# Sink columns gathered into one tile with three turns a pair, and the router's last totals spread out, in a fused attention and mixture-of-experts kernel

## The chip, the cores and the metric

The kernel runs on one core of a Trainium2 chip. The metric is the device time of one execution in microseconds (us). Before the change it was measured three times: 1429.05, 1426.62 and 1429.05 us, median 1429.05 us.

## The reference

Three stages follow each other, on two batches of 768 tokens with 8 heads of 64, so 1536 tokens of 512 features.

```python
# attention: a query sees 4 sink keys and a window of 128 keys behind it
scores = scale * np.matmul(q, k.transpose(0, 1, 3, 2))
keep = (pos[None, :] < n_sink) | ((rel >= 0) & (rel < window))
scores = np.where(keep, scores, -1e9); scores -= np.max(scores, -1, keepdims=True)
a = np.exp(scores); a = a / (np.sum(a, -1, keepdims=True) + 1e-09)
out = np.matmul(a, v)
# soft mixture of 8 experts: 8 rounds of row and column scaling of P
P = np.exp(x @ w_gate - max)
for _ in range(8):
    P /= P.sum(1, keepdims=True) + 1e-09
    P /= P.sum(0, keepdims=True) + 1e-09
    P *= N / E
for e in range(E):
    out += P[:, e:e + 1] * (np.maximum(x @ w1[e], 0.0) @ w2[e])
# gated layer
return (x @ w_a) * (x @ w_b) @ w_out
```

All in 32 bits. Where the kernel works with high and low parts (`..._hi`, `..._lo`, `xoh`, `xol`), it splits a 32-bit number in two and multiplies in three passes.

## The kernel before

Each engine has its own program, and semaphores (`s["..."]`) order them. Attention comes first, in 8 pairs of heads (`PAIRS`); pair p is head pair i = p // 2 of batch b = p % 2. A pair has six query tiles j of 128 queries. The scores of a tile are 128 rows by 128 (j = 0) or 272 columns: 128 keys of the tile before, 16 sink keys (`SINK`), and 128 of the tile itself. The probabilities of one head lie in `pr`, all six tiles behind each other.

The pairs are pipelined by two. In the loop step p, TensorE (`pair(p)`) multiplies the values of pair p (`weigh`), turns the probabilities of pair p+1 (`turn`) and makes the scores of pair p+2 (`scores`), mixed tile by tile. A turn is a group of up to four 128x128 transposes per head into one PSUM bank (head a = 0 into bank 4, a = 1 into bank 5, for the last pair banks 0 and 1 in every second turn); ScalarE copies the bank of head 0 and VectorE that of head 1 to `pt` (`copy_turned`), and only then may the next turn write the bank (semaphores `turn_act`, `turn_dve`). There are four turns a pair: key tiles 0 and 1, key tiles 2 and 3, the sink columns of query tiles 2 to 5 (four transposes of 128 columns that start at the 16 sink columns, of which the rest is multiplied by zeros), and key tiles 4 and 5. `TURN_ORDER` puts the sinks third.

VectorE adds the mask to the scores and takes their row minimum (`mask_scores`, line 1340), ScalarE takes the exponential with the row sum (`exps`, line 1022). VectorE makes reciprocals of the sums (lines 1348, 1353); TensorE spreads them over 64 rows in `widen` (line 618), which waits for `recip` and for all masks of pair p+2 (`masked`, its PSUM banks are theirs). Then comes `weigh`: line 641 for the window, line 648 for the sinks with the values in `vz`, whose rows beyond the 16 sinks are zero. `scale_outputs` on VectorE (line 1374) writes the result to `x32`; GpSimd and ScalarE make sums and parts of it for the next stage.

SyncE issues the loads of queries and keys (`load_pair`, lines 303 and 306, for pair p once the buffers of pair p-2 are free), of the first two pairs' values (`load_values`) and of the first weights; ScalarE issues the later pairs' values (`next_values`, lines 1050 and 1051). GpSimd copies the 16 sink keys between the key tiles (`sink_columns`, line 421) when a pair's queries and keys have landed.

The experts come next: for step n (an expert's half) and token half pi, `group(n, pi)` makes on TensorE the products P1 to P7 for two weight blocks (line 676 to 678, 128x384) and projects six token tiles (`project`, 128x512) into two PSUM banks in turn, which VectorE adds to `acc` (`add_expert`). In step 0 the router runs beside it: `sinkhorn(it)` on VectorE does columns(it-1) and rows(it), and TensorE sums over partitions with `column_total(it)` (line 718). Totals 0 to 3 stand in projections 2 to 5 of group (0, 0), total 4 in projection 0 and totals 5, 6, 7 in projections 2, 3, 4 of group (0, 1), by `total_in`. Between them VectorE also splits the next weights (`next_weights`, `ws_lo`, line 1406).

Of the kernel before, what the change touches and what calls it, by code (L numbers as in the profile page):

```python
# [25 lines left out]
P = 128  # L26
SINK = 16
# [6 lines left out]
def build(nc, qT, kT, v, sizes, w_gate, w1, w2, w_a, w_b, w_out, out):  # L34
# [43 lines left out]
    with ctx:  # L78
# [36 lines left out]
        with ExitStack() as att:  # L115
# [32 lines left out]
        with ExitStack() as router:  # L148
# [9 lines left out]
            "qk_in1", "sinks_in", "qk_hi", "qk_lo", "v_in0", "v_in1", "scores", "masked", "exped", "sums", "recip",  # L158
# [33 lines left out]
        TURN_ORDER = (0, 1, 3, 2)  # L192
# [104 lines left out]
        def _(sp):  # L297
# [10 lines left out]
            def load_values(b):  # L308

                sp.dma_start(vs[:, b], v_rows[b][:, :, 0:P]).then_inc(s[f"v_in{b}"], 16)  # L310
                sp.wait_ge(s["sink_zero"], 1)
                sp.dma_start(vz[0:SINK, b], v_rows[b][0:SINK, 0, 0:P]).then_inc(s[f"v_in{b}"], 16)
# [36 lines left out]
            load_values(0)  # L349
            sp.dma_start(wg[:], w_gate.rearrange("(c p) e -> p c e", p=P)).then_inc(s["gate_in"], 16)  # L350
            fits = chosen(sp)
            with sp.If(fits == 1):
                load_values(1)
                for sub in range(2):
                    load_w1(0, 0, sub)
                for i in range(1, KC):
                    for b in range(B):
                        load_pair(i, b)
                sp.wait_ge(s["qk_lo"], 2 * PAIRS)
                load_w2(0, 0)  # L360
            with sp.Else():
                for landed in ("qk_in0", "qk_in1"):
                    sp.wait_ge(s[landed], 32)
                sp.wait_ge(s["v_in0"], 32)
# [31 lines left out]
        def _(pool):  # L396
# [19 lines left out]
            def sink_columns(p):  # L416
# [6 lines left out]
                    .then_inc(s["sinks_in"], 1)  # L423

# [97 lines left out]
            with pool.If(fits == 1):  # L522
# [3 lines left out]
                sink_columns(B)  # L526
                for p in range(PAIRS - 2):
                    if p + 3 < PAIRS:
                        sink_columns(p + 3)
# [5 lines left out]
                    token_parts_lo(p)  # L535
                weight_sums(0, 1)
# [24 lines left out]
        def _(pe):  # L561
# [23 lines left out]
            def turn(p, q):  # L585
                i = TURN_ORDER[q]
                for a in range(2):
# [3 lines left out]
                    ahead = 4 * p + q + (1 if p < PAIRS - 1 or q == 0 else 0)  # L591
# [3 lines left out]
                    if i < 3:  # L595
                        parts = []
                        for kb in (2 * i, 2 * i + 1):
                            parts.append((kb, cur(kb), (kb % 2) * 2 * P))
                            if kb + 1 < QT:
                                parts.append((kb + 1, prev(kb + 1), (kb % 2) * 2 * P + P))  # L600
                    else:

                        parts = [(j, start_of[j] + P, (j - 2) * P) for j in range(2, QT)]
# [19 lines left out]
            def weigh(p):  # L623
                i, b = divmod(p, B)
                pe.wait_ge(s[f"v_in{b}"], 32 * (i + 1))
                HB = S // 2
                for bank in range(2):
                    if p > 0:
                        pe.wait_ge(s["scaled"], 2 * (p - 1) + bank + 1)
                    pe.wait_ge(s["turn_act"], 4 * p + bank + 4)  # L630
                    pe.wait_ge(s["turn_dve"], 4 * p + bank + 4)
# [125 lines left out]
            with pe.If(fits == 1):  # L757


                def pair(p):  # L760
                    for q in range(4):
                        if p == -1 and q < 3:
                            scores(p + 2, (2 * q, 2 * q + 1))
                        if p + 1 >= 0:
# [1103 lines left out]
```

## Time and profile before

| | |
|---|---|
| median of three | 1429.05 us |
| the profiled execution | 1427.72 us |
| its span, first to last instruction | 1425.9 us |
| PE / DVE / ACT / POOL busy | 1398.4 / 786.6 / 497.4 / 205.9 us |
| attention, up to the last pair's values | about the first 122 us of the span |
| mean granted TensorE clock | 0.998 of 2.4 GHz |

PE is TensorE's matmul side and PEld its weight load, DVE is VectorE, ACT ScalarE, POOL GpSimd, SP SyncE; a q behind a name is the engine's queue, in which DMAs are issued. In the page's slices PE is busy nine tenths of the time or more but for the first two slices. Times of one instruction overlap with the next by some tens of ns, so that a step is better read from start to start.

### The profile page before, as it was taken

How to read it: one execution, taken by the hardware profiler on the slowest of the kernel's cores; microseconds unless marked ns; L12 is line 12 of the kernel's file. 1: busy time of each engine (PE TensorE's matmuls, PEld its weight loads, DVE VectorE, ACT ScalarE, POOL GpSimd, SP SyncE). 2: the span in 40 equal slices, each digit the busy share in tenths (PEclk: the TensorE clock that was granted, in tenths of full speed). 3: DMA queues.
4: the chain of work that ended last, by engine and by line, in shares of the span. 5: the costliest groups of instructions: out<-in, count | busy, mean ns of one | idle time of the engine just before them, and what ended most of it. 6: DMA issues, size and time to landing. Idle time of an engine off the chain costs nothing.

```text
span 1425.9 us, 21028 instructions
## 1 busy us (share of the span) xinstructions
PE 1398.4 (98%) x7592; PEld 1254.4 (88%) x7592; DVE 786.6 (55%) x1505; ACT 497.4 (35%) x1081; POOL 205.9 (14%) x265
## 2 busy tenths in 40 slices
PE   6989999999999999999999999999999999999999
PEld 5778888888999888899988889998888999999998
DVE  7886674544545354444545444454544566656665
ACT  6784232222324232232423223242322443232331
POOL 2254010110101011010101101010111321101100
PEclk9999999999999999999999999999999999999999
DMA  5220000101000010100001010000100011001002
GB/s 175 91 65 31 31 30 31 59 16 45 30 29 29 29 59 15 44 29 29 29 29 59 15 44 29 29 29 29 59 16 30 15 32 44 31 29 45 30 1 89
DMA packets 49724, 56.45 MB, mean 40 GB/s; under 512 B 2432, under 2 KB 37376, under 8 KB 49664
## 3 DMA queue, kind: packets, MB, share of 16 engines
q1 hardware_dynamic: 44768, 53.26, 11.2%
q10 hardware_dynamic: 4896, 2.41, 0.6%
q8 instruction: 36, 0.59, 0.2%
q14 instruction: 24, 0.20, 0.0%
HBM read 52.51 MB, written 3.15 MB: 39 GB/s over the span
## 4 chain that ended last, share of the span: by engine, by line
PE 94%; DVE 3%; ACT 2%; issue 1%; DMA 0%; DVEq 0%
PE ps L676 30%; PE ps L678 30%; PE ps L677 30%; ACT pr L1022 1%; PE ps L641 1%; PE ps L606 1%; PE ps L618 1%; PE ps L747 1%; DVE pr L1340 1%; PE ps L702 1%; DVE pt L1361 0%; PE ps L648 0%; PE ps L580 0%; DVE wsl L1406 0%; ACT pt L1031 0%
## 5 line engine op out<-in xcount | busy, mean ns | idle before, releaser
L676 PE MATMUL ps<-xoh,wsh 128*128 128x384 f32 x1232 | 413.4, 336 | 0.0
L678 PE MATMUL ps<-xol,wsh 128*128 128x384 f32 x1232 | 412.5, 335 | 0.0
L677 PE MATMUL ps<-xoh,wsl 128*128 128x384 f32 x1232 | 412.1, 335 | 0.0
L676 PE MATMUL ps<-w2h,hh 128*128 128x512 f32 x912 | 360.7, 395 | 0.8 <-DVE acc L1626 0.8
L678 PE MATMUL ps<-w2l,hh 128*128 128x512 f32 x912 | 359.8, 395 | 0.0
L677 PE MATMUL ps<-w2h,hl 128*128 128x512 f32 x912 | 359.6, 394 | 0.0
L1631 DVE SCALAR_TENSOR_TENSOR acc<-ps,g_now,acc 128x512 f32<-128x512 f32 x180 | 135.1, 751 | 201.7 <-PE ps L678 201.7
L676 PEld LDWEIGHTS ps<-xoh,wsh 128*128 128x128 f32 x1232 | 231.4, 188 | 3.8
L677 PEld LDWEIGHTS ps<-xoh,wsl 128*128 128x128 f32 x1232 | 231.3, 188 | 3.7
L678 PEld LDWEIGHTS ps<-xol,wsh 128*128 128x128 f32 x1232 | 231.2, 188 | 0.0
L678 PEld LDWEIGHTS ps<-w2l,hh 128*128 128x128 f32 x912 | 171.7, 188 | 39.8
L676 PEld LDWEIGHTS ps<-w2h,hh 128*128 128x128 f32 x912 | 171.9, 188 | 37.0 <-DVE acc L1626 1.2
L677 PEld LDWEIGHTS ps<-w2h,hl 128*128 128x128 f32 x912 | 171.8, 188 | 35.7
L444 POOL TENSOR_TENSOR sst<-raw 128x256 f32<-128x256 f32 x44 | 32.9, 747 | 1036.0 <-DVE wsl L1406 1031.4
L1140 ACT COPY st<-ps 128x384 f32<-128x384 f32 x96 | 46.1, 480 | 376.2 <-PE ps L678 376.2
L1604 DVE TENSOR_TENSOR st<-ps,st 128x384 f32<-128x384 f32 x96 | 53.5, 558 | 124.8 <-PE ps L678 124.8
L1604 DVE TENSOR_TENSOR ab<-ps,ab 128x384 f32<-128x384 f32 x96 | 53.5, 558 | 85.6 <-PE ps L678 85.6
L1612 DVE SCALAR_TENSOR_TENSOR hl<-ps,hh 128x384 fp32r<-128x384 f32 x64 | 35.7, 557 | 77.2 <-ACT hh L1153 76.7
L1406 DVE TENSOR_TENSOR wsl<-raw,wsh 128x512 fp32r<-128x512 f32 x88 | 62.8, 730 | 15.7 <-ACT wsh L1003 15.7
L1003 ACT CAST wsh<-raw 128x512 fp32r<-128x512 f32 x88 | 51.9, 621 | 55.2 <-POOL raw L446 55.2
L1153 ACT ACTIVATE hh<-ps 128x384 fp32r<-128x384 f32 x64 | 31.5, 491 | 106.1 <-PE ps L678 106.1
L1140 ACT COPY ab<-ps 128x384 f32<-128x384 f32 x96 | 46.1, 480 | 55.6 <-PE ps L678 55.6
(150 smaller groups left out, 1305.0 us busy)
## 6 DMA issues: line engine op xcount, KB each, us to landing
raw<-in_w_dram SPq DMA_DIRECT2D x32, 512.0 KB, 3.4
raw<-in_w_dram SPq DMA_DIRECT2D x16, 1024.0 KB, 5.4
rk<-in_k_dram SPq DMA_DIRECT2D x8, 384.0 KB, 3.7
rq<-in_q_dram SPq DMA_DIRECT2D x8, 384.0 KB, 4.0
raw<-in_w_a_dram SPq DMA_DIRECT2D x6, 512.0 KB, 3.4
raw<-in_w_b_dram SPq DMA_DIRECT2D x6, 512.0 KB, 3.6
raw<-in_w_out_dram SPq DMA_DIRECT2D x6, 512.0 KB, 3.6
out_dram<-acc SPq DMA_DIRECT2D x12, 256.0 KB, 2.0
```

Source lines behind the costliest of these rows:

```text
L444: nc.gpsimd.tensor_tensor(s1, a21, a22, ALU.add).then_inc(s["s_sum"], 1)
L606: mm = nc.tensor.transpose(ps[:, bank, dst:dst + P], pr[:, r, src:src + P], ident[:])
L676: nc.tensor.matmul(o, ah, bh, start=first, stop=False, skip_group_check=True)
L677: nc.tensor.matmul(o, al, bh, start=False, stop=False, skip_group_check=True)
L678: return nc.tensor.matmul(o, ah, bl, start=False, stop=last, skip_group_check=True)
L1003: nc.scalar.copy(ws_piece(wsh, sub, j), ws_raw(sub, j)).then_inc(s["w_hi"], 1)
L1140: nc.scalar.copy((st, ab)[sub][:, slot, :], ps[:, bank_of(sub, name), 0:HT]).then_inc(s["kept"], 1)
L1153: nc.scalar.activation(hh[:, 2 * sub + 1, 0, :], ps[:, bank_of(sub, "P4"), 0:HT], ACT.Relu)\
L1406: nc.vector.tensor_tensor(ws_piece(wsl, sub, j), ws_raw(sub, j), ws_piece(wsh, sub, j).bitcast(F32), ALU.subtract)\
L1604: nc.vector.tensor_tensor(t, ps[:, bank_of(sub, name), 0:HT], t, ALU.add).then_inc(s["c_add"], 1)
L1612: nc.vector.scalar_tensor_tensor(out=hl[:, 2 * sub + m, half, :], in0=src, scalar=0.0, in1=hh[:, 2 * sub + m, half, :].bitcast(F32), op0=A ...
L1631: ins = nc.vector.scalar_tensor_tensor(out=acc[:, tile, :], in0=ps[:, Y_BANK + k % 2, :], scalar=g_now[:, tile:tile + 1], in1=acc[:, tile, ...
```

## The change

In attention a pair has three turns in place of four. GpSimd copies the 16 sink columns of query tiles 2 to 5 of both heads (2 x 4 x 16 = 128 columns) into one tile `psink` (`sink_probabilities`), and TensorE transposes it once, as a fourth transpose of head 0 in the third turn (which now waits for `sinks_out`). The turned tile has a block of 16 rows for each head and query tile, so `vz` holds the 16 sink values at eight places with zeros elsewhere. Each place has its own small DMA (16 rows of 64 values); SyncE now issues all values, one large and eight small DMAs a pair, and in the order of its queue pair p+2's queries and keys come ahead of pair p's values. The sinks' matmuls are eight of 64x128 in place of two of 64x128 and two of 64x384.

In the router, total 4 moves ahead of P2 of block 1, total 5 between the first halves of projections 0 and 1, totals 6 and 7 to projections 2 and 4; `sinkhorn(5)` on VectorE moves into the products, 6, 7 and 8 behind tiles 0, 2 and 4, and the next weights are split one piece a tile.

```diff
-            vz = sa("vz", [P, B, P], F32)
-            pt = sa("pt", [P, 2, 4, 512], F32)
+            vz = sa("vz", [P, B, QT - 2, P], F32)
+            pt = sa("pt", [P, 2, 3, 512], F32)
+            psink = sa("psink", [P, B, P], F32)
...
+            def load_values(i, b):
+
+                if i > 0:
+                    sp.wait_ge(s["pv_done"], 2 * (B * (i - 1) + b) + 2)
+                sp.dma_start(vs[:, b], v_rows[b][:, :, i * P:(i + 1) * P]).then_inc(s[f"v_in{b}"], 16)
+                if i == 0:
+                    sp.wait_ge(s["sink_zero"], 1)
+                for a in range(2):
+                    for jj in range(QT - 2):
+                        row = D * a + SINK * jj
+                        cols = slice(i * P + D * a, i * P + D * a + D)
+                        sp.dma_start(vz[row:row + SINK, b, jj, D * a:D * a + D], v_rows[b][0:SINK, 0, cols])\
+                            .then_inc(s[f"v_in{b}"], 16)
...
-                load_values(1)
+                load_values(0, 1)
                 for sub in range(2):
                     load_w1(0, 0, sub)
+                load_pair(1, 0)
+                load_pair(1, 1)
                 for i in range(1, KC):
                     for b in range(B):
-                        load_pair(i, b)
+                        if i + 1 < KC:
+                            load_pair(i + 1, b)
+                        load_values(i, b)
...
+            def sink_probabilities(p):
+
+                r = 2 * (p % B)
+                if p >= B:
+                    pool.wait_ge(s["turned"], 2 * TURNS * (p - 1))
+                pool.wait_ge(s["exped"], 2 * QT * (p + 1))
+                tiles = pr[:, r:r + 2, start_of[2]:SW].rearrange("p a (j w) -> p a j w", w=width[2])
+                nc.gpsimd.tensor_copy(psink[:, p % B, :].rearrange("p (a j n) -> p a j n", a=2, n=SINK),
+                                      tiles[:, :, :, P:P + SINK]).then_inc(s["sinks_out"], 1)
...
                 sink_columns(B)
+                sink_probabilities(0)
                 for p in range(PAIRS - 2):
+                    sink_probabilities(p + 1)
                     if p + 3 < PAIRS:
                         sink_columns(p + 3)
...
                     token_parts_lo(p)
+                sink_probabilities(PAIRS - 1)
                 weight_sums(0, 1)
...
+                    if q == 2 and a == 0:
+                        pe.wait_ge(s["sinks_out"], p + 1)
+                        mm = nc.tensor.transpose(ps[:, bank, 3 * P:4 * P], psink[:, p % B, :], ident[:])
                     mm.then_inc(s["turned"], 1)
...
-                    q0 = max(2 * P, lo)
-                    for a in range(2):
-                        rows = slice(D * a, D * a + D)
-                        mm = nc.tensor.matmul(ps[rows, O_BANK + bank, q0 - lo:hi - lo], vz[:, b, rows],
-                                              pt[:, a, 3, q0 - 2 * P:hi - 2 * P], start=False, stop=True,
-                                              skip_group_check=True)
+                    if bank == 0:
+                        pe.wait_ge(s["turn_act"], TURNS * p + 4)
+                    for j in range(max(2, 3 * bank), 3 * bank + 3):
+                        q0 = j * P - lo
+                        for a in range(2):
+                            rows = slice(D * a, D * a + D)
+                            mm = nc.tensor.matmul(ps[rows, O_BANK + bank, q0:q0 + P], vz[:, b, j - 2, rows],
+                                                  pt[:, 0, 2, 3 * P:4 * P], start=False, stop=True,
+                                                  skip_group_check=True)
...
                 unit_product("P5", n, 1, pi)
+                if isinstance(n, int) and n == 0 and pi == 1:
+                    column_total(4)
                 unit_product("P2", n, 1, pi)
...
+                if isinstance(n, int) and n == 0 and pi == 1:
+                    column_total(5)
                 project(n, pi, 1, (0,))
...
-                    if pi == 1 and k == 0:
-                        return 4
-                    if pi == 1 and 2 <= k <= 4:
-                        return k + 3
+                    if pi == 1 and k in (2, 4):
+                        return 5 + k // 2
...
-            def next_values(p):
...
+                if isinstance(n, int) and n == 0 and pi == 1:
+                    sinkhorn(5)
+                add_product(n, 1, pi, 1)
...
-                    if isinstance(n, int) and n == 0 and pi == 1 and 5 + k <= ITERS:
-                        sinkhorn(5 + k)
                     if pi == B - 1:
-                        next_weights(n, k, closing)
+                        next_weights(n, k, closing or (isinstance(n, int) and n == 0))
+                    if isinstance(n, int) and n == 0 and pi == 1 and k % 2 == 0:
+                        sinkhorn(6 + k // 2)
```

ScalarE's `copy_turned` copies 512 columns in all three turns, VectorE's 384 in the third; the counts of the waits on `turned`, `turn_act`, `turn_dve` and `v_in` follow.

On TensorE, from the third turn of a pair to `widen`, before (`ps` is PSUM, `pr` the probabilities, `esum` the reciprocals):

```order
L606 MATMUL ps<-ident,pr 128x128 [waits exped,turn_act]
L606 MATMUL ps<-ident,pr 128x128 [waits exped] x3
L606 MATMUL ps<-ident,pr 128x128 [waits exped,turn_dve]
L606 MATMUL ps<-ident,pr 128x128 [waits exped] x3
L606 MATMUL ps<-ident,pr 128x128 [waits exped,turn_act]
L606 MATMUL ps<-ident,pr 128x128 [waits exped] x2
L606 MATMUL ps<-ident,pr 128x128 [waits exped,turn_dve]
L606 MATMUL ps<-ident,pr 128x128 [waits exped] x2
L618 MATMUL ps<-ident,esum 64x128 [waits masked,recip]
```

and now:

```order
L628 MATMUL ps<-ident,pr 128x128 [waits exped,turn_act]
L628 MATMUL ps<-ident,pr 128x128 [waits exped] x2
L631 MATMUL ps<-ident,psink 128x128 [waits sinks_out]
L628 MATMUL ps<-ident,pr 128x128 [waits exped,turn_dve]
L628 MATMUL ps<-ident,pr 128x128 [waits exped] x2
L643 MATMUL ps<-ident,esum 64x128 [waits masked,recip]
L643 MATMUL ps<-ident,esum 64x128 x11
```

The third turn has seven transposes in place of eight, one of them from `psink`, and the fourth turn of six, with its two waits for the copies, is gone; `widen` follows the third turn.

On SyncE, from the first pair's values to pair 2's keys and queries, before:

```order
L310 DMA vs<-in_v_dram 128x6x128
L312 DMA vz<-in_v_dram 16x128
L350 DMA wg<-in_w_gate_dram 128x4x8
L209 TENSOR_LOAD in_range
L209 ISA x2
L352 COMPARE_AND_BRANCH
L310 DMA vs<-in_v_dram 128x6x128
L312 DMA vz<-in_v_dram 16x128
L316 DMA raw<-in_w_dram 128x4x256 x2
L303 DMA rk<-in_k_dram 128x6x128
L306 DMA rq<-in_q_dram 128x768
```

and now:

```order
L314 DMA vs<-in_v_dram 128x6x128
L321 DMA vz<-in_v_dram 16x64 x8
L360 DMA wg<-in_w_gate_dram 128x4x8
L211 TENSOR_LOAD in_range
L211 ISA x2
L362 COMPARE_AND_BRANCH
L314 DMA vs<-in_v_dram 128x6x128
L321 DMA vz<-in_v_dram 16x64 x8
L326 DMA raw<-in_w_dram 128x4x256 x2
L305 DMA rk<-in_k_dram 128x6x128
L308 DMA rq<-in_q_dram 128x768
```

Sixteen small value loads in place of two stand ahead of pair 2's keys and queries.

On VectorE in group (0, 1), from the tile of projection 0 (`acc`) to that of projection 1, with the router's steps (`ctot`, `gate`, `rsum`, `csum`) and the split weights (`wsl`), before:

```order
L1626 COPY acc<-ps 128x512
L1583 TENSOR_SCALAR ctot<-ps 128x8
L1584 RECIPROCAL ctot<-ctot 128x8
L1585 SCALAR_TENSOR_TENSOR gate<-gate,ctot 128x96
L1574 TENSOR_REDUCE rsum<-gate 128x12
L1575 TENSOR_SCALAR rsum<-rsum 128x12
L1576 RECIPROCAL rsum<-rsum 128x12
L1577 TENSOR_TENSOR gate<-gate,rsum 128x96
L1579 TENSOR_REDUCE csum<-gate 128x8
L1406 TENSOR_TENSOR wsl<-raw,wsh 128x512 x2
L1406 TENSOR_TENSOR wsl<-sst,wsh 128x768
L1626 COPY acc<-ps 128x512
```

and now:

```order
L1642 COPY acc<-ps 128x512
L1422 TENSOR_TENSOR wsl<-raw,wsh 128x512
L1599 TENSOR_SCALAR ctot<-ps 128x8
L1600 RECIPROCAL ctot<-ctot 128x8
L1601 SCALAR_TENSOR_TENSOR gate<-gate,ctot 128x96
L1590 TENSOR_REDUCE rsum<-gate 128x12
L1591 TENSOR_SCALAR rsum<-rsum 128x12
L1592 RECIPROCAL rsum<-rsum 128x12
L1593 TENSOR_TENSOR gate<-gate,rsum 128x96
L1595 TENSOR_REDUCE csum<-gate 128x8
L1642 COPY acc<-ps 128x512
L1422 TENSOR_TENSOR wsl<-raw,wsh 128x512
```

One piece of the weights stands ahead of the router's step where three stood behind it, and no router step follows tile 1 any more.

## Rows read from the trace of the kernel before

**Rows 1.** which engines the chain that ended last ran over, from the page

```profile
PE 94%; DVE 3%; ACT 2%; issue 1%; DMA 0%; DVEq 0%
```

**Rows 2.** windows: us, busy us and (instructions) per engine, PEclk, DMA share, GB/s

```profile
110.00:120.00 10.00, 6.79 (x52) 5.54 (x54) 7.48 (x15) 5.49 (x10) 5.26 (x6) 0.66 0.17 53
```

**Rows 3.** chain in order of time, one pair: start, us, what

```profile
48.16 1.11 PE ps L606 x8
49.29 0.69 DVE pt L1361
51.62 1.53 PE ps L618 x24
...
54.45 1.30 PE ps L641 x16
```

**Rows 4.** timeline of the same pair, in order: start, us, engine, line, operation

```profile
45.62 0.85 PEld L606 LDWEIGHTS ps<-ident,pr 128*128 128x128 f32 x8
...
50.67 0.87 PE L606 MATMUL ps<-ident,pr 128*128 128x128 f32 x6 [0.47 <-ACT pt L1031]
...
51.34 0.22 DVE L1353 RECIPROCAL esum<-esum 128x12 f32<-128x12 f32 x1
...
55.47 0.25 PEld L648 LDWEIGHTS ps<-pt,vz 128*64 128x64 f32 x4
```

**Rows 5.** timeline of ScalarE, the fourth copy of a late pair

```profile
102.78 0.46 ACT L1031 COPY pt<-ps 128x384 f32<-128x384 f32 x1
```

**Rows 6.** timeline of SyncE's queue at the start

```profile
4.32 0.63 SPq L312 DMA_DIRECT2D vz<-in_v_dram  x1
...
7.18 1.80 SPq L312 DMA_DIRECT2D vz<-in_v_dram  x1
9.03 0.98 SPq L316 DMA_DIRECT2D raw<-in_w_dram  x2
...
10.66 0.63 SPq L306 DMA_DIRECT2D rq<-in_q_dram  x1
```

**Rows 7.** timeline of GpSimd: sink keys of pair 2

```profile
16.95 0.25 POOL L421 COPY rk<-rk 128x80 f32<-128x80 f32 x1 [2.40 <-DMA rq<-in_q_dram]
```

**Rows 8.** window at the start: PE busy, PEclk, DMA share, GB/s

```profile
12.00:15.00 3.00, 2.73 (x22) 1.00 1.05 351
```

**Rows 9.** timeline of TensorE, third and fourth turn of pair 0, widen

```profile
22.91 1.09 PE L606 MATMUL ps<-ident,pr 128*128 128x128 f32 x8 [0.26 <-ACT pt L1031]
25.54 0.88 PE L606 MATMUL ps<-ident,pr 128*128 128x128 f32 x6 [1.54 <-ACT pt L1031]
26.35 1.53 PE L618 MATMUL ps<-ident,esum 128*64 128x128 f32 x24
```

**Rows 10.** timeline of VectorE: the reciprocal of pair 0

```profile
24.65 0.22 DVE L1353 RECIPROCAL esum<-esum 128x12 f32<-128x12 f32 x1
```

**Rows 11.** window in the last pair: PE busy, PEclk, DMA share, GB/s

```profile
113.00:114.00 1.00, 0.01 (x1) 0.54 0.00 0
```

**Rows 12.** chain in order of time, the last pair

```profile
114.74 2.83 PE ps L618 x24
...
120.08 1.30 PE ps L641 x16
```

**Rows 13.** timeline of TensorE in group (0, 1), after gaps

```profile
186.33 0.40 PE L678 MATMUL ps<-w2l,hh 128*128 128x512 f32 x1
187.50 0.50 PE L676 MATMUL ps<-w2h,hh 128*128 128x512 f32 x1 [0.77 <-DVE acc L1626]
...
189.87 0.39 PE L718 MATMUL ps<-csum,ones 128*128 128x8 f32 x2 [0.70 <-DVE csum L1579]
...
193.36 0.39 PE L718 MATMUL ps<-csum,ones 128*128 128x8 f32 x2 [0.23 <-DVE csum L1579]
```

**Rows 14.** timeline of VectorE: pieces of the next weights

```profile
184.70 1.28 DVE L1406 TENSOR_TENSOR wsl<-raw,wsh 128x512 fp32r<-128x512 f32 x2
```

**Rows 15.** timeline of VectorE: the same operation beside GpSimd's

```profile
105.95 2.90 DVE L1406 TENSOR_TENSOR wsl<-raw,wsh 128x512 fp32r<-128x512 f32 x2 [0.70 <-ACT wsh L1003]
```

More of the change, by code:

```diff
@@ L157, in build @@
             "past", "flags_in", "const_ready", "ident_zero", "lim_step", "range_ready", "mask_ready", "qk_in0",
-            "qk_in1", "sinks_in", "qk_hi", "qk_lo", "v_in0", "v_in1", "scores", "masked", "exped", "sums", "recip",
+            "qk_in1", "sinks_in", "sinks_out", "qk_hi", "qk_lo", "v_in0", "v_in1", "scores", "masked", "exped", "sums", "recip",
             "sink_zero", "turned", "turn_act", "turn_dve", "recip_wide", "wide_in", "pv_done", "scaled", "out_hi", "out_lo",
@@ L190, in build @@
         GROUPS = QT * KC * B
-        TURN_ORDER = (0, 1, 3, 2)
+        TURNS = 3
+        LANDINGS = 16 * (1 + 2 * (QT - 2))
         def turned_bank(p, q, a):
@@ L585, in turn @@
             def turn(p, q):
-                i = TURN_ORDER[q]
                 for a in range(2):
@@ L589, in turn @@
                     bank = turned_bank(p, q, a)
-                    ahead = 4 * p + q + (1 if p < PAIRS - 1 or q == 0 else 0)
+                    ahead = TURNS * p + q + (1 if p < PAIRS - 1 or q == 0 else 0)
                     pe.wait_ge(s["turn_act"] if a == 0 else s["turn_dve"], ahead)
@@ L594, in turn @@
                         pe.wait_ge(s["masked"], 4 + 2 * QT * PAIRS)
[L595 to L603, printed above, removed]
+                    parts = []
+                    for kb in (2 * q, 2 * q + 1):
+                        parts.append((kb, cur(kb), (kb % 2) * 2 * P))
+                        if kb + 1 < QT:
+                            parts.append((kb + 1, prev(kb + 1), (kb % 2) * 2 * P + P))
                     for j, src, dst in parts:
@@ L760, in pair @@
                 def pair(p):
-                    for q in range(4):
-                        if p == -1 and q < 3:
+                    for q in range(TURNS):
+                        if p == -1:
                             scores(p + 2, (2 * q, 2 * q + 1))
-                        if p + 1 >= 0:
-                            turn(p + 1, q)
-                        if p >= 0 and p + 2 < PAIRS and q < 3:
+                        turn(p + 1, q)
+                        if p >= 0 and p + 2 < PAIRS:
                             scores(p + 2, (2 * q, 2 * q + 1))
@@ L1025, in copy_turned @@
             def copy_turned(p, q):
-                i = TURN_ORDER[q]
-                act.wait_ge(s["turned"], 8 * p + 2 * q + 1)
+                act.wait_ge(s["turned"], 2 * TURNS * p + 2 * q + 1)
                 if p >= 1:
                     act.wait_ge(s["pv_done"], 2 * p)
-                w = 3 * P if i == 2 else 512
-                nc.scalar.copy(pt[:, 0, i, 0:w], ps[:, turned_bank(p, q, 0), 0:w]).then_inc(s["turn_act"], 1)
+                nc.scalar.copy(pt[:, 0, q, :], ps[:, turned_bank(p, q, 0), :]).then_inc(s["turn_act"], 1)
             def outputs_hi(p, late):
@@ L1066, in pair @@
             def pair(p):
-                for q in range(4):
+                for q in range(TURNS):
                     if p >= 0 and p + 1 < PAIRS:
@@ L1071, in pair @@
                         outputs_hi(p, q == 1)
-                    if p >= 0 and q == 0:
-                        next_values(p)
-                    if p + 2 < PAIRS and q < 3:
+                    if p + 2 < PAIRS:
                         exps(p + 2, (2 * q, 2 * q + 1) if q < 2 or p < 0 else (2 * q,))
@@ L1355, in copy_turned @@
             def copy_turned(p, q):
-                i = TURN_ORDER[q]
-                dve.wait_ge(s["turned"], 8 * p + 2 * q + 2)
+                dve.wait_ge(s["turned"], 2 * TURNS * p + 2 * q + 2)
                 if p >= 1:
                     dve.wait_ge(s["pv_done"], 2 * p)
-                w = 3 * P if i == 2 else 512
-                nc.vector.tensor_copy(pt[:, 1, i, 0:w], ps[:, turned_bank(p, q, 1), 0:w]).then_inc(s["turn_dve"], 1)
+                w = 3 * P if q == 2 else 512
+                nc.vector.tensor_copy(pt[:, 1, q, 0:w], ps[:, turned_bank(p, q, 1), 0:w]).then_inc(s["turn_dve"], 1)
             def take_wide(p):
@@ L1412, in pair @@
                     scale_outputs(p)
-                for q in range(4):
+                for q in range(TURNS):
                     if p >= 0 and p + 1 < PAIRS:
@@ L1417, in pair @@
                         output_sum(p, q)
-                    if p + 2 < PAIRS and q < 3:
+                    if p + 2 < PAIRS:
                         if p >= -1 or q > 0:
```

23 lines of the change are left out of this document (6 added, 17 removed).

## The prediction

> **What bounds the kernel now.** I read the page's chain first: PE carries 94% of it [rows 1], so only what moves PE's end counts. Then the windows of ten microseconds: they tell a filled stretch from one in which PE waits. From about 200 us on PE is filled and the change touches nothing there; in attention PE is short by a tenth, and in the last pair by a third, where the granted clock falls too [rows 2]. So the question is how long attention and the router's first step last. For these I went through the chain in order of time, and then the timelines around its joints.
>
> In the steady pairs (1 to 4 are alike) the chain does not run from turn to turn. It goes from the third turn (start 48.16) over VectorE's copy of it (49.29), the four masks of the last tiles behind that copy, and the reciprocal (51.34, ends 51.56) to `widen` (51.62) [rows 3, 4]. TensorE's fourth turn stands in the time between: it starts at 50.67 after a wait for ScalarE's copy [rows 4], and when it is done TensorE waits for the reciprocal. The reader should see this: the turn that is removed lies in a wait that another chain fills.
>
> **Turns, per pair.** Removed on TensorE: seven transposes of 0.107 us (eight weight loads in 0.85 us [rows 4]), 0.75 us. Six of them lie in the fourth turn, beside the masks: they bring nothing. The seventh is in the third turn, on the chain: 0.11 us. VectorE's third copy shrinks from 512 columns to 384, from 0.69 [rows 3] to about 0.56 us: 0.13 us on the chain. Its fourth copy comes after the reciprocal and is off it. So a steady pair gains 0.24 us, not 0.75, and TensorE will stand idle for about 1.3 us ahead of `widen`. The sinks' matmuls keep their columns (2x128 + 2x384 = 8x128), and four weight loads take 0.25 us, 0.06 each [rows 4], no more than 128 columns stream in: nothing either way; if loads don't hide, 0.06 for each of eight more, 0.5 us a pair. Four steady pairs: -0.96 us. The pair after them: VectorE is late there by a held-up small instruction, so only the copy counts: -0.13 us. In the last steps the chain runs over ScalarE, which loses a copy of 0.46 us, 0.36 from start to start [rows 5]; then over VectorE, whose third copy shrinks again: together -0.5 us. The issue of values leaves ScalarE's queue; it lay beside a wait, nothing.
>
> **GpSimd.** New are eight copies of 128 columns. The nearest row is a copy of 80 columns, 0.25 us [rows 7]; I take 0.35. In the middle pairs GpSimd makes them a step ahead, hidden by its idle time. For pair 6 the copy stands behind the weight sums and ends within 0.2 us of its transpose: 0 to 0.3 us. The larger zero fill of `vz` takes about 0.6 us more, hidden behind the loads. Between 0 and 0.35 us a pair are to be paid if VectorE is held up by these copies, 2.8 us at most; I take 0.
> A rule is to be weighed here. VectorE's two splits of 128x512 took 2.90 us beside GpSimd's additions [rows 15] and 1.28 without [rows 14]. The Trainium skill, GPSIMD Engine Reference, "Key points", says that GpSimd shares its SBUF interfaces with VectorE, with contention where VectorE has two SBUF inputs; by that the sum would be up to 2.8 us worse, and the trace agrees with it at rows 15. The masks and copies of the steady chain read PSUM for one input, and the sum leaves them unheld.
>
> **The start is where the change pays.** SyncE's queue runs in order. Before pair 2's keys and queries stood two small value loads, now sixteen. One took 0.63 us, another 1.80 [rows 6]. Fourteen more at 0.63 are 8.8 us: the weights' loads go out at 17.8 and not 9.03, pair 2's at 18.9 to 20.1. Landing: before, 7.9 us passed from 9.03 to GpSimd's copy at 16.95 [rows 6, 7], with about 0.4 MB of values queued ahead, 1.1 us at 351 GB/s [rows 8]. So 17.8 + 6.8 to 7.9 = 24.6 to 25.7; I take 25.1. Behind it in GpSimd's order stand the sink keys of pair 2 (0.25) and then the first gathered copy (0.35), for which pair 0's third turn waits: about 25.8 with the semaphores. That turn was due at 22.91 [rows 9]. The rest of it 0.5, VectorE's copy 0.56, the reciprocal 0.22: `widen` at 27.2 against 26.35 [rows 9], +0.9 us. Without this wait it would start behind the reciprocal, which ended at 24.87 [rows 10]: -1.45 us. All pairs follow from here, so the shift reaches the end whole.
>
> **The clock.** In the last pair, after a stretch in which TensorE mostly waited, the granted clock fell to half (1.2 GHz) at about 113.1 [rows 11]. `widen` then took 2.83 in place of 1.53, and from its start to the second half of `weigh` 5.34 passed in place of 2.83 [rows 12, 3]: 2.5 us lost before it rose. At the start the new wait leaves TensorE idle from about 23.2 to 25.8 and again for nearly 1 us. The longest idle time there now is 1.54 us [rows 9], with the clock kept. Between the two I hold a fall for a little likelier than not. Price: 0 or +2.4 us, since it is just after the fall that `widen` and `weigh` run.
>
> **The router.** In group (0, 1) TensorE waits for VectorE: the gap from 186.33 to 187.50 is 1.17 us where 0.23 is a matmul's pace, so 0.94 lost; the others show 0.70 and 0.23 of idle, with the overlap of 0.17 each 0.87 and 0.40 [rows 13]. Sum 2.2 us, and some 0.2 ahead of the first. Now: total 5 meets a `csum` that VectorE made during the products, with TensorE's work of 4 us between. VectorE then adds tile 0, splits one piece (0.6, half of 1.28 [rows 14]) and makes a router's step of 2.05 us, at about 185.1; TensorE reaches total 6 at 184.4: a new wait of 0.7. Total 7 and the tiles have 0.7 us to spare. Gain 2.4 - 0.7 = 1.7 us. Bounds: nothing is gained if the new wait is as long as the old ones (0), and 2.4 if none is left. Moved into the products, the step delays an addition by 0.45 us, and the one behind it by nothing.
>
> **Sum**, against the profiled execution's own 1427.72 us (span 1425.9, 1.8 around it; the median of the three runs is 1.3 higher): +0.9 (start) +2.4 (clock) -0.96 -0.13 -0.5 (turns) -1.7 (router) = 0.0, so 1427.7 us. No change that can be measured: 0.2% is 2.9 us, about what a measurement of this kernel can tell from none.
>
> **Rivals.**
> 1. *The clock holds at the start.* All else as above: -2.4, 1425.3 us. For it speaks that the three transposes of the waiting turn and its end fall into the idle time; against it that this idle time is longer than any that kept the clock.
> 2. *The start's wait is not there*: small loads go out at 0.4 us or less, or their issue overlaps, so that pair 2 lands by about 22.5. Then `widen` starts at 24.9: -1.45 -1.6 -1.7 = -4.8, 1422.9 us. For it: the new loads carry half the bytes. Against: the issue time does not follow the bytes, since 8 KB took 0.63 and 384 KB of queries too [rows 6].
> 3. *The small loads cost more, and the kernel gets slower.* One mechanism: the one of the two that stands at the place where eight now stand took 1.80 us [rows 6]. At the mean of the two, 1.2 us, fourteen cost 17 us, pair 2 lands 8 us later than I take, and the end moves by as much: 1435.7 us. It decides from 0.84 us a load on (2.9 us more over fourteen). For it the row; against it that the 1.80 is the first small load after a branch, and the next ones in the queue run at 0.63 again.
> 4. *It doesn't do what it says*: turns gain 0.75 a pair after all, because masks and reciprocal are earlier than I see. Then 0.5 more for each of seven, -3.5, 1424.2 us, near rival 2, with which I count it.
>
> **Chances.** Forecast 0.36, rival 1 0.27, rivals 2 and 4 0.17, rival 3 0.15, the rest (GpSimd's hold-ups, a router that gains nothing) 0.05. Faster by over 0.2%: 0.17, 0.11 of rival 1 (its -2.4 is close to the border), 0.02 of the rest: 0.30. Slower: 0.13 of rival 3, 0.04 of the forecast, 0.02: 0.19. Same: 0.51. The range goes from just under rival 2, 1422.5, into rival 3 up to 1432.5, which also holds the 2.8 us of GpSimd.
>
> **What would show it.** In the changed profile: SyncE's queue with sixteen small loads of about 0.6 us up to 17.8, and GpSimd's sink keys of pair 2 at about 25; pair 0's third turn waiting for GpSimd; `widen` of pair 0 at about 27.2; PEclk at 0.5 for some us from about 26 on, or not. In the steady pairs 3.2 us from the third turn to `widen` and an idle 1.3 us ahead of it, and a period 0.24 us shorter; if it is shorter by 0.7, my reading of the chain is wrong. In the router one wait of TensorE ahead of total 6, and projections 3 and 5 without gaps. Wrong altogether would make me a gap later than 200 us, or a third turn of pairs 6 and 7 that waits for `psink`.

## The result, and the profile after

The changed kernel takes 1422.78 us (median of 8 runs, 1422.49 to 1423.88), the kernel before 1426.92 (8 runs, 1425.47 to 1429.05): 0.997 of the time, 95% interval 0.9961 to 0.9979, so 0.29% or 4.1 us faster. I had forecast 1427.7, no change that can be measured. The time lies in my range, 0.3 us from its lower end, but the forecast's own case did not come: the forecast is 4.9 us too high, and I had given "faster by over 0.2%" only 0.30. The range held because its lower bound was taken from rival 2. The profiled executions are 1427.72 and 1422.64, their spans 1425.9 and 1420.7: 5.2 us to explain.

The page's chain, against [rows 1]:

```profile
PE 94%; DVE 2%; ACT 1%; SPq 1%; DMA 1%; issue 1%; POOL 0%; DVEq 0%
```

SyncE's queue (SPq) and a load are now on it. The chain in order of time shows where (start, us, what):

```profile
14.92 0.57 SPq L305
...
15.54 7.71 DMA rq<-in_q_dram
...
23.30 0.25 POOL rk L435
23.55 0.24 POOL psink L446
...
23.84 0.33 PE ps L631
...
24.54 0.56 DVE pt L1377
25.10 0.14 DVE esum L1370
...
25.29 1.53 PE ps L643 x24
```

This is the wait that I had put at the start, link by link: pair 2's queries, its sink keys on GpSimd, the gathered copy, the psink transpose (L631), VectorE's copy, the reciprocal, `widen` (L643). It is only 1.9 us earlier than I had it: `widen` at 25.29, where before it was at 26.35 [rows 9]. SyncE's own timeline says why:

```profile
4.33 3.87 SPq L321 DMA_DIRECT2D vz<-in_v_dram  x8
...
10.08 3.78 SPq L321 DMA_DIRECT2D vz<-in_v_dram  x8
13.90 0.97 SPq L326 DMA_DIRECT2D raw<-in_w_dram  x2
```

Eight small loads take 3.78 and 3.87 us, 0.47 to 0.48 each and not 0.63, and the 1.80 of [rows 6] does not come again. And the clock held here (windows: PE, PEld, DVE, ACT and POOL busy, PEclk, DMA share, GB/s):

```profile
22.00:23.00 1.00, 0.34 (x6) 0.12 (x2) 1.00 (x7) 1.00 (x5) 0.00 (x0) 1.00 0.75 286
...
24.00:25.00 1.00, 0.50 (x4) 0.26 (x3) 0.46 (x1) 1.00 (x6) 0.00 (x0) 1.00 0.05 18
25.00:26.00 1.00, 0.71 (x14) 0.72 (x16) 0.23 (x2) 1.00 (x4) 0.49 (x2) 1.00 0.00 0
```

PE starts `widen` at full clock, so the 2.4 us that I had added for a fall are not there. A steady pair, in order of time, against [rows 3]:

```profile
46.99 0.55 PE ps L628 x3
...
47.98 0.61 PE ps L607 x6
48.59 0.43 DVE pr L1357
...
50.11 0.15 DVE esum L1370
...
50.31 0.76 PE ps L643 x9
```

Third turn to `widen`: 3.32 us, 3.46 before (48.16 to 51.62 [rows 3]); the three masks that are left out follow each other at 0.36 us. Between turn and masks stand PE's scores (L607) where VectorE's copy (L1361) stood. So the copy's saving fell off the chain.

To compare fourteen profiled executions, I take landmarks from each: the start of the first `widen` (w1), from it to the start of the last (w8), from there to the first matmul of the logits, on to the first accumulator copy of group (0, 0), from its last copy to the first of group (0, 1), and from that to the last. This table is worked out from timelines (the 14.0 us from the first to the last copy of group (0, 0), the same in both, are left out); the end is 1227.71 to 1227.82 us behind the last landmark in every kernel, so nothing later differs.

| kernel | w1 | w1 to w8 | w8 to logits | to first copy | between groups | group (0, 1) |
|---|---|---|---|---|---|---|
| before | 26.35 | 88.39 | 7.21 | 27.65 | 18.45 | 16.02 |
| after | 25.29 | 87.33 | 6.05 | 27.07 | 18.68 | 14.57 |
| difference | -1.06 | -1.06 | -1.16 | -0.58 | +0.23 | -1.45 |

The terms sum to -5.08; the rest of the 5.2 is rounding and -0.1 behind the last landmark.

### The profile page after: what moved, and what is told of

It reads as the page before. It is cut to its first block, busy times and chain, and to the rows that moved or that the text cites. A ratio compares the mean times of both kernels' runs of the same rounds, so it can differ in the third digit from the quotient of the medians.

```text
span 1420.7 us, 21067 instructions
## 1 busy us (share of the span) xinstructions
PE 1388.8 (98%) x7600; PEld 1250.9 (88%) x7600; DVE 783.2 (55%) x1497; ACT 494.2 (35%) x1073; POOL 210.5 (15%) x273
## 4 chain that ended last, share of the span: by engine, by line
PE 94%; DVE 2%; ACT 1%; SPq 1%; DMA 1%; issue 1%; POOL 0%; DVEq 0%
PE ps L704 30%; PE ps L706 30%; PE ps L705 30%; PE ps L666 1%; ACT pr L1051 1%; PE ps L643 1%; PE ps L628 1%; DVE pr L1357 1%; PE ps L775 1%; DMA rq<-in_q_dram 1%; PE ps L730 1%; SPq L321 0%; PE ps L676 0%; DVE pt L1377 0%; DVE acc L1800 0%
```

## The experiments

Executions of the kernel before lie up to 4.7 us apart, those of the changed kernel 1.4, and the intervals of the ratios are 0.18 to 0.27% wide (2.6 to 3.9 us). So what is said of differences below a microsecond rests on landmarks. The first one scatters too: w1 is 24.76 to 25.77 in the eight profiles with the changed kernel's start (mean 25.29), and 26.26 to 26.64 in the three with the start of before (mean 26.42), so the start's gain is 1.1 us by the means as well.

**1. The logits' copy alone.** The diff also moves `logits_out(1)` on VectorE, of which my prediction says nothing.

```
-add_product(n, 1, pi, 1)
 if opening: logits_out(1)
+add_product(n, 1, pi, 1)
```

> The kernel before with one line moved: in the group with the logits, the copy of the second batch's logits (lt) stands ahead of the add_product of x=1 on DVE. Theory A (a step my prediction did not see: before, PE stood 0.53 us for lt; with the copies earlier that wait goes): 0.6 us faster than before, 1426.3 against 1426.9; PE's wait for lt gone, the first accumulator copy of the router's group 0.5 to 0.6 us nearer to the last widen. Theory B (the copy, put earlier, holds back DVE's add_product and what PE waits for behind it): within 0.2 us of before.

1426.22 us against 1426.94, ratio 0.9994 (0.9985 to 1.0003): the time alone decides nothing. The landmark "to first copy" is 27.06, against 27.65 before; all others but the clock's (w8 to logits, 6.39) stay. Before, PE stood here behind the late copy:

```profile
143.21 0.93 PE L710 MATMUL ps<-ident,lt 40*128 40x40 f32 x12 [0.53 <-DVE lt L1442]
```

In this kernel that wait is gone. Theory A holds: 0.59 us.

**2. The router's part alone**: the kernel before with totals 4 and 5, the sinkhorn steps and the logits' copy as after.

```
 unit_product("P5", n, 1, pi)
+column_total(4)
 unit_product("P2", n, 1, pi)
 ...
+column_total(5)
 project(n, pi, 1, (0,))
```

> The kernel before with the whole router part of the change (column totals 4 and 5 two projections apart, the sinkhorn steps at every second accumulator copy, the logits copy earlier) and with four turns a pair in attention. Theory A (the parts add, each at what the two traces show): logits copy -0.6 and router group -1.3, so 1.9 us faster than before (1425.0); PE waits of about 0.6 and 0.3 us for csum remain in the second group. Theory B (the whole gain comes from attention, and the router's part is paid back by DVE's sums being held up beside POOL): 0.6 us faster or less.

1425.68 us, ratio 0.9992 (0.9983 to 1.0001). Landmarks: 27.07, 18.68, 14.57, each as in the changed kernel, so 0.58 and 1.22 us come from the router whatever attention does. That is theory A by the landmarks; the time, 1.3 us less, is not clear of noise and lies between the two.

**3. Attention's part alone**: the changed kernel with all of that undone.

> The changed kernel with the router part put back as it was before (totals, sinkhorn steps and logits copy), three turns a pair kept. Theory A (parts add; the start -1.1, four steady pairs -0.5, the pair after -0.15, the last pair -0.4, and from the last widen to the logits between 0 and -1.2 by the clock): 2.1 to 3.3 us faster than before, 1423.6 to 1424.8. Theory B (the rise of the clock in the last pair was chance and the start too): under 1.2 us faster.

1425.30 us, ratio 0.9987 (0.9978 to 0.9996), 1.6 us faster. w1 25.49, w1 to w8 87.35, w8 to logits 6.83, the router's landmarks as before (27.66, 18.45, 16.02). Theory A's parts are there in the profile, with 0.4 of the 1.2 us of clock. The medians show 1.6 us, between theory A's 2.1 to 3.3 and theory B's 1.2.

**4. The logits' copy put back** in the changed kernel.

```
-logits_out(1); sinkhorn(5); add_product(n, 1, pi, 1)
+sinkhorn(5); add_product(n, 1, pi, 1); logits_out(1)
```

> The changed kernel with the copy of the second batch's logits put back behind the add_product of x=1. Theory A (the order of this copy is worth what PE waited for lt before, 0.53 us): 0.6 us slower than the changed kernel, 3.5 us faster than before, and PE waits about 0.5 us for lt again. Theory B (order without effect): the time of the changed kernel, 4.1 us faster than before.

1423.68 us, ratio 0.9975 (0.9966 to 0.9984); "to first copy" is 27.66 again. Theory A, the mirror of the first run.

**5. Pair 2's keys and queries first.**

```
+load_pair(1, 0); load_pair(1, 1)
 load_values(0, 1)
 for sub in range(2): load_w1(0, 0, sub)
-load_pair(1, 0); load_pair(1, 1)
```

> The changed kernel with the keys and queries of pair 2 asked for ahead of the second batch's values, their small pieces and the first weights. Theory A (the late sink keys hold only the short last turn of the start: POOL copies psink at 23.49 us, 0.3 us behind the turn that stands ready): the first widen at 24.9 to 25.1 us instead of 25.3, everything behind it as much earlier, 0.2 to 0.4 us less in all. Theory B (my prediction: the small loads set the start, 14 of them at 0.63 us): the first widen 2 us earlier. Theory C (values now late for the first weigh): weigh waits for v_in, slower by up to 3 us.

w1 is 24.56: 0.73 us earlier than in the profile of the changed kernel. With GpSimd's sink keys done at 15, PE's third turn no longer stops before its psink transpose, and 1.77 us lie between this turn and `widen`:

```profile
22.79 0.55 PE ps L628 x3
23.34 0.11 PE ps L631
...
24.56 1.53 PE ps L643 x24
```

In the changed kernel the turn starts at 23.16, and 2.13 us lie between the two:

```profile
23.16 0.55 PE L628 MATMUL ps<-ident,pr 128*128 128x128 f32 x3 [0.82 <-ACT pt L1058]
```

So the wait for `psink` costs 0.36 us of the 0.73, which is theory A's 0.2 to 0.4. The other 0.37 is the earlier start of the turn. It does not come from pair 2's load: in run 8, which keeps the late load, the turn starts at 22.78. Over the eight profiles with the changed kernel's start the turn starts at 22.78 to 23.46, and the wait, worked out with the same 1.77, is 0 to 0.54 us.

That this wait is real shows across kernels: GpSimd's sink keys of pair 2 start at 22.78 to 23.79 us in the eight profiles that share its start and at 24.38 in the next run, and w1 comes 1.98 to 2.03 us behind them in all nine (23.30 and 25.29; 24.38 and 26.36). In the profile of run 4 (2.03) the turn was the later of the two. The end did not gain: 1423.03 us, ratio 0.9971 (0.996 to 0.9981), with w8 to logits 7.51, the longest of all, in its profile.

**6. Pair 2 later.**

```
+sp.wait_ge(s["raw1_in1"], 16)
 load_pair(1, 0); load_pair(1, 1)
```

> The changed kernel with the keys and queries of pair 2 held back on SyncE until both first pieces of the weights have landed. Theory A (a late sink-key copy on POOL holds psink, and with it the third turn and the first widen, one to one; the clock holds): sink keys at 25 to 27 us, first widen about 2 us behind them, the end later by exactly that shift, 2 to 4 us. Theory B (my prediction's second term): the longer idle stretch of PE also takes the clock to its lower level behind the wait, and 1 to 2.4 us come on top between the first widen and the second. Theory C: the shift is made up by the pairs behind it, no change at the end.

1427.25 us, ratio 1.0001 (0.9992 to 1.0010): the whole gain is gone. w1 26.36, 1.07 later than after; and the second `widen` comes 14.00 us behind it, not 12.51. Chain and windows:

```profile
24.38 0.25 POOL rk L436
...
26.36 2.83 PE ps L644 x24
```

```profile
24.00:25.00 1.00, 0.08 (x1) 0.08 (x2) 0.00 (x0) 0.85 (x4) 0.57 (x3) 1.00 0.91 254
...
26.00:27.00 1.00, 0.64 (x6) 0.64 (x8) 0.60 (x3) 1.00 (x2) 0.00 (x0) 0.51 0.20 77
```

Granted clock 0.51, the lower level of 1.2 GHz, and `widen` takes 2.83. This is theory B, my start with its clock term, a microsecond of wait further on. The shift was smaller than either theory's 2 to 4 us, since this load, with the first weights already landed and only pair 3 queued behind it, landed 4.08 us behind its issue at 20.25. The profiled run is the fastest of 11 (1425.22), 2.0 us under their median, so its landmarks (1.07 and 1.49) understate the usual price; its mean granted clock was 0.998, where the six slowest had 0.995 or 0.996.

**7. The same with PE kept at work**: 8 transposes more ahead of pair 0's psink transpose.

```
 if q == 2 and a == 0:
+    if p == 0:
+        for _ in range(8): matmul(ps[:, 7, HT:512], ident, ident)
     pe.wait_ge(s["sinks_out"], p + 1)
```

> The kernel with pair 2's keys and queries held back, and with 8 extra transposes of the identity on PE ahead of the first pair's psink transpose, into columns that nothing reads, so that PE works while it would wait for POOL (their result is not used). Held back alone, the first widen stood at 26.36 us, took 2.83 us and the second came 14.00 us behind it, against 1.53 and 12.51 in the changed kernel. Theory A (the clock fell there because PE had stood): the first widen at the same time, 26.4 us, but 1.53 us long, and 12.5 us from first to second widen: 1.5 us less than with the load held back alone, 1423.9 by the profile's landmarks. Theory B (the longer widen came from the DMA traffic or another cause): 14.0 us from first to second widen remain.

w1 26.82 (0.4 later than expected), but `widen` takes 1.53 and the second is 12.52 behind. 1425.46 us, ratio 0.9984 (0.9975 to 0.9993), 0.17% below run 6. Theory A: idle PE is what dropped the clock there.

**8. The scores of the last tiles ahead of the third turn.**

```
-if p == -1: scores(p + 2, ...)
+if p == -1 or (q == 2 and p + 2 < PAIRS): scores(p + 2, ...)
 turn(p + 1, q)
```

> The changed kernel with the scores of the last two tiles of the pair after next ahead of the third turn on PE (and their masks ahead of the copy of that turn on DVE) in the six steps that have both. Theory A (the third turn is followed on the chain by PE's scores, then four masks, then the reciprocal; with the scores ahead, DVE masks while PE turns): the period of a steady pair falls from 12.51 to about 12.1 us, 2 us less in all. Theory B (DVE is the bound of this stretch: four masks, the copy and the reciprocal stand in a row in either order): the period stays within 0.1 us of 12.51. Theory C (the copy of the third turn comes too late for the weighing): period above 12.6, slower.

On VectorE the masks of these tiles stand ahead of the turn's copy as well. The period falls from 12.51 to 12.30, half of what theory A had; w1 to w8 is 86.50, 0.83 less. The copy and the reciprocal now end the pair, and the third turn waits behind scores that VectorE's masks release:

```profile
46.61 0.35 DVE pr L1357
...
47.03 0.65 PE ps L607 x5
47.67 0.48 PE ps L628 x3
...
48.62 0.56 DVE pt L1377
49.18 0.14 DVE esum L1370
...
49.37 1.53 PE ps L643 x24
```

1422.47 us, ratio 0.9970 (0.9959 to 0.9981), not to be told from the changed kernel by its time.

**9. The last sinkhorn steps ahead of the next weights' low parts** on VectorE.

```
+sinkhorn(6 + k // 2)
 next_weights(n, k, ...)
-sinkhorn(6 + k // 2)
```

> The changed kernel with the three last sinkhorn steps of DVE ahead of the subtraction of the next weights, not behind it. Theory A (PE's two waits for csum in the second router group, 0.60 and 0.34 us, come from DVE's sums standing behind the weights' low parts): both waits gone, first to last accumulator copy of that group 14.57 falls to about 14.0, 0.6 to 0.9 us less in all. Theory B (the wait of 0.60 is set by the total one projection earlier, the other by DVE sharing its port with POOL): 0.3 us less or nothing. Theory C (the weights' low parts come late for the next step): what is won is given back before P1 of the next step.

The changed kernel waits at two totals, where before waited at three places [rows 13]:

```profile
181.79 0.39 PE L746 MATMUL ps<-csum,ones 128*128 128x8 f32 x2 [0.60 <-DVE csum L1595]
188.19 0.39 PE L746 MATMUL ps<-csum,ones 128*128 128x8 f32 x2 [0.34 <-DVE csum L1595]
```

Here neither wait is left, and group (0, 1) takes 13.30 us, not 14.57: 1.27 less, above theory A's range. The end is 1227.81 behind it, so the low parts are in time (not C). 1421.65 us, ratio 0.9963 (0.9950 to 0.9977), 1.1 us under the changed kernel by the medians. B is right on the second of the two waits. In the changed kernel (VectorE's timeline, then GpSimd's) the router's step of the last total fell beside GpSimd's weight sums:

```profile
184.31 0.95 DVE L1422 TENSOR_TENSOR wsl<-sst,wsh 128x768 fp32r<-128x768 f32 x1
...
185.61 0.66 DVE L1601 SCALAR_TENSOR_TENSOR gate<-gate,ctot 128x96 f32<-128x96 f32 x1
```

```profile
185.42 0.74 POOL L468 TENSOR_TENSOR sst<-raw 128x256 f32<-128x256 f32 x1 [43.57 <-DVE wsl L1422]
```

In the kernel of this run the step comes first, and the sums start when it is over (the same two views):

```profile
185.45 0.26 DVE L1601 SCALAR_TENSOR_TENSOR gate<-gate,ctot 128x96 f32<-128x96 f32 x1
```

```profile
188.14 0.73 POOL L468 TENSOR_TENSOR sst<-raw 128x256 f32<-128x256 f32 x1 [45.03 <-DVE wsl L1422]
```

0.66 against 0.26 us for one operation. The Trainium skill, GPSIMD Engine Reference, "Key points", has VectorE and GpSimd share SBUF interfaces, with contention where VectorE reads two inputs from SBUF, as this one does (gate and ctot); the two traces agree with that. The step of line 1591, with one input, took 0.41 us beside GpSimd and 0.17 without. From the start of line 1599 to the next accumulator copy or split there are 2.88 us in the changed kernel and 2.02 here. So, as an estimate from these rows, the hold-up of 0.86 us is more than the wait of 0.34 at this total, which would not be there without it. At the other total, with its 0.60, line 1601 took 0.26 us in both kernels: that wait is the order's alone.

**10. PE kept at work in the last pair**: 6 transposes behind the second turn of pair 7, 10 behind the third.

```
 turn(p + 1, q)
+if p == PAIRS - 2 and q > 0:
+    pe.wait_ge(s["wide_in"], PAIRS - 1)
+    for _ in range(6 if q == 1 else 10): matmul(ps[:, 3, HT:512], ident, ident)
```

> The changed kernel with 16 extra transposes of the identity on PE in the last pair (6 behind its second turn, 10 behind its third), into columns that nothing reads, where PE stood 1.60 and 2.75 us (their result is not used). Theory A (the clock falls at the last widen because PE stood, and when it rises again varies from run to run: from the last widen to the first logits 6.05 to 7.51 us in eight profiles): the last widen takes 1.53 us and the logits come about 4.6 to 4.8 us behind it, 1.3 to 2.9 us less, the median of all runs near 1420.8 (2 us less) and the runs nearer to each other. Theory B (the extra work stands in the way of the last turn or widen): the last widen later than 12.02 us behind the one before, gain under 0.5 us. Theory C (the clock falls anyway): widen 2.83 us again, no change.

The windows of the changed kernel in that stretch, and the last `widen` of this one:

```profile
111.00:112.00 1.00, 0.00 (x0) 0.00 (x0) 1.00 (x3) 0.76 (x1) 0.47 (x1) 0.99 0.00 0
112.00:113.00 1.00, 0.38 (x4) 0.38 (x6) 0.57 (x2) 0.54 (x2) 0.43 (x1) 0.50 0.00 0
```

```profile
111.14 2.40 PE L796 MATMUL ps<-ident 128*128 128x128 f32 x20
114.08 1.53 PE L643 MATMUL ps<-ident,esum 128*64 128x128 f32 x24 [0.54 <-DVE esum L1375]
```

The last `widen` comes 12.04 behind the one before, as ever, takes 1.53 and not 2.83, and the logits follow 4.71 us behind it. The nine profiles with three turns and without these transposes have 6.05 to 7.51 us there, mean 6.56, so the clock kept is worth 1.85 us on average. Theory A. 1421.22 us, ratio 0.9955 (0.9941 to 0.9968), 1.6 us under the changed kernel by the medians. Its profile shows one thing more: the clock fell at the start, in code that is the changed kernel's, word for word.

```profile
25.00:26.00 1.00, 0.96 (x12) 0.96 (x14) 0.00 (x0) 1.00 (x3) 0.33 (x2) 0.69 0.00 0
26.00:27.00 1.00, 1.00 (x14) 1.00 (x12) 0.93 (x2) 0.76 (x1) 0.00 (x0) 0.50 0.00 0
```

From w1 to the next `widen` 14.18 us there. This execution took 1422.81, the other four 1420.57 to 1421.43. In the seven other profiles with the changed kernel's start this did not happen.

**11 and 12. Both orders, and all three.** Runs 8 and 9 together, then with the transposes of run 10.

> The changed kernel with both orders that helped by the landmarks: the scores of the last two tiles ahead of the third turn (0.83 us less from first to last widen) and the last sinkhorn steps ahead of the next weights (1.27 us less in the second router group). Theory A (they lie on the chain in two places and add): 2.1 us less than the changed kernel, 1420.7. Theory B (one is given back): 1421.6 or more.

1421.41 us, ratio 0.9957 (0.9943 to 0.9970). Landmarks 86.50 and 13.34: both gains are there in full, 2.06 us; the median shows 1.4 of it (1.9 by the ratios, 0.9957 against 0.997), within its uncertainty. Between A and B by the time, A by the landmarks.

> The changed kernel with both orders and with the 16 extra transposes in the last pair (their result is not used). Theory A (all three add): 4 us less than the changed kernel, about 1418.7, and 8 us less than before. Theory B (with the scores ahead, the last pair stands otherwise and the extra work costs what it saves): the time of the kernel with both orders.

1419.35 us, ratio 0.9946 (0.9932 to 0.9959): 8.0 us less than the kernel before by the medians. 86.50, 4.72, 13.34: all three add. This is the best version of this study.

## Where the prediction was right and where it was wrong, by its own steps

**The start's wait: right mechanism, size wrong, and with it the sign.** I had +0.9, -1.45 without the wait and 2.3 for it; measured are -1.06. The first part was right: in the changed kernel the third turn at 23.16 and the 1.77 us of run 5 give 24.93 without the wait, -1.42. The wait adds 0.36 us and not 2.3. Everything behind the sink keys came as worked out (2.1 us from them to `widen`, measured 1.99). The load in front was mis-sized: the small loads' issue is 0.48 us each, and the 1.80 of before did not come again. I had one row, 0.63, for all fourteen, and gave the case of cheaper loads too little weight. Pair 2's issue began 4.0 us earlier than my 18.9, and its landing only 1.8 us earlier than my 25.1, because the load was not held by its issue alone: from 16 to 22 us the DMA moved 343 GB/s,

```profile
13.00:15.00 2.00, 1.82 (x16) 1.45 (x12) 1.59 (x10) 2.00 (x10) 1.84 (x1) 1.00 0.05 9
...
16.00:22.00 6.00, 6.00 (x48) 5.09 (x48) 4.04 (x21) 5.28 (x23) 0.00 (x0) 1.00 1.04 343
```

which is the weights' pieces and pairs 2 and 3 at once, behind two microseconds at 9 GB/s in which SyncE issued small loads. That the load waited for other traffic fits run 6, where it took 4.08 us from issue to landing and not 7.71. The shift reaches the end whole, as I said: where the clock held at the start and the scores stand as in the changed kernel, w1 to w8 is 87.31 to 87.36 us with w1 anywhere from 24.56 to 26.82.

**The clock at the start: the term that failed outright.** I had +2.4 as "a little likelier than not". The clock held in seven of the eight profiles with this start, the changed kernel's own among them. The mechanism is real: run 6 and the profile of run 10 show it, and run 7 takes it away by work alone. But its price there is 1.5 and 1.7 us, not 2.4. I had set the step on a wait that came out shorter than forecast. Start and clock together miss by 0.9 + 1.06 + 2.4 = 4.4 us; the other terms below (+0.5 pairs, +0.5 router, -0.6 logits, -1.2 the last pair's clock) come to -0.7 and complete the 5.1 of the profiles. What came is close to rival 2 (1422.9), though by loads at 0.48 us and not by its "0.4 us or less".

**Steady pairs: -0.13 each, not -0.24.** The period is 12.51 for 12.63 or 12.64. That the removed turn lies in a wait was right: PE idles 1.39 us ahead of `widen` (I said 1.3), and rival 4's 0.75 a pair is out. What failed is the 0.13 for VectorE's shorter copy: PE's scores behind the turn (L607, 0.61 us) end later than it, and only the seventh transpose counts. The pair after gains 0.15 (said 0.13) and the step behind it 0.39; from the first to the last `widen` 1.06, where I had 1.59.

**GpSimd in attention.** The gathered copy takes 0.29 to 0.30 us (I took 0.35), but for the last pair's, which stands beside VectorE's split of weights and takes 0.75; and no turn after the first pair's waits for it in the changed kernel. The hold-up of VectorE by GpSimd that I had weighed for attention and taken at 0 did not show there, but in the router (run 9).

**The router: -1.22, not -1.7.** The new wait at total 6 is 0.60 (said 0.7). Missed: a second wait of 0.34 at the last total, where VectorE's step of 0.26 took 0.66. Run 9 shows that these waits were worth 1.27, and that the second came of GpSimd's work beside it, by the estimate there: this was the hold-up that I had weighed for attention alone.

**Not in the sum at all:** the logits' copy, -0.58 (runs 1 and 4), a line of the diff that I passed over; and the clock in the last pair, -1.16 in the profiles. Nothing shows the latter to be the change's: w8 to logits is 6.38 to 7.21 with four turns (three profiles, mean 6.66) and 6.05 to 7.51 with three (nine, mean 6.56, runs 10 and 12 left out). It fits that the profiles stand 5.1 us apart and the medians 4.1: without it, -1.06 -1.06 -0.58 +0.23 -1.45 is -3.9. What sets the moments of the fall and of the rise stays open.

## What to carry to other kernels

Where many equal steps are added, the price of one can decide the sign of a term: 0.48 or 0.63 us for each of fourteen small loads was 2.1 us here, more than the +0.9 that I had for the start, so give such a term its range. An engine that waits near the point where its clock was seen to fall has two costs, the wait and the lower clock; a few matmuls of no use in the wait bought 1.6 us here (by the medians), and putting the router's steps ahead of the weights' on VectorE another 1.3 (by the landmarks). Read each moved line of a diff against the waits of the engine that it feeds, the small ones too.

## What the runs showed of the hardware that I had not expected

- Eight small loads in a row cost 3.78 to 4.62 us of issue at the start of all eleven kernels that have them (0.47 to 0.58 each), where the two of before had taken 0.63 and 1.80.
- The granted clock can differ between executions of one piece of code. In run 10, PE stood 0.47, 0.27 and 0.79 us ahead of the first `widen` and the clock fell; in the changed kernel it stood 0.82 and 0.79 us there and in the kernel of run 11 0.73, 0.30 and 0.79, and the clock held. So the sum of the idle time alone does not decide it.
- In the last pair it fell in all twelve profiles without the transposes there, but at different times, between 109.5 and 116 us (read in windows of half a microsecond), and came back between 114 and 120; from the last `widen` to the logits pass 6.05 to 7.51 us, against 4.7 with PE kept at work. The Trainium skill, TensorE: Matmul & The Clock Gate, "What's actually happening", calls the time until the clock rises variable from run to run, and the profiles here agree.
- The scatter of the times goes with the clock. Of 33 executions of the kernel before, the ten with a mean granted clock of 0.998 took 1428.1 us on average, the eighteen with 0.999 took 1426.8 and the four with 1.0 took 1425.4.
